# VectorE makes the low part of h in the two 256-token tiles, in place of GpSimd

### What is the reference?

```python
def _attn_ref(r, k, v, w, u):
    for t in range(S):
        kt, vt, rt = (k[:, :, t], v[:, :, t], r[:, :, t])
        cur = np.einsum('bhd,bhe->bhde', u[None] * kt, vt)
        y[:, :, t] = np.einsum('bhd,bhde->bhe', rt, state + cur)
        state = w[None, :, :, None] * state + np.einsum('bhd,bhe->bhde', kt, vt)
    return y

def _moe_ref(x, w_gate, w_val, w_out):
    g = x @ w_gate
    silu = g * (1.0 / (1.0 + np.exp(-g)))
    val = x @ w_val
    return (silu * val @ w_out)

# reference: attention (4 x 768 tokens, 8 heads of 48), then _moe_ref on its
# 3072 x 384 result (d_ff 1536), then RMS norm, gain and the same form again (moe2)
```

### What does the change do?

`AHEAD` is 2, so `t < AHEAD` are the two tiles of 256 tokens, and `POOL_LATER` is 1. In these tiles VectorE subtracts in the slot behind that of the product, before anything else of that slot. GpSimd does the rest as before, and waits before its first subtraction for all 24 of VectorE's.

```diff
@@ VectorE @@
+            def split_h(t, f):
+                n = t * FT + f
+                dve.wait_ge(h_hi_done, n + 1)
+                reach(dve, down_done, n - 2)
+                nc.vector.tensor_tensor(h_lo[:, f % 3, 0:WIDTH[t]], h_raw[:, f % 2, 0:WIDTH[t]], h_hi[:, f % 3, 0:WIDTH[t]].bitcast(F32),
+                                        ALU.subtract).then_inc(h_lo_done, 1)
+
...
             for t in range(TILES1):
                 for s, (kind, f) in enumerate(ORDER):
+                    for i in range(FT):
+                        if t < AHEAD and min(ORDER.index(("val", i)) + POOL_LATER, SLOTS - 1) == s:
+                            split_h(t, i)
                     if kind == "val":
                         product_h(t, f)
                     if s == LAST_VAL and t + 1 < TILES1:
@@ GpSimd @@
             def split_h(t, f):
                 n = t * FT + f
                 pool.wait_ge(h_hi_done, n + 1)
+                if n == AHEAD * FT:
+
+                    pool.wait_ge(h_lo_done, n)
                 reach(pool, down_done, n - 2)
...
-                        if min(ORDER.index(("val", f)) + POOL_LATER, SLOTS - 1) == s:
+                        if t >= AHEAD and min(ORDER.index(("val", f)) + POOL_LATER, SLOTS - 1) == s:
                             split_h(t, f)
```

### Where does the old version spend its time?

One profiled execution on the slowest core, in us unless ns is written; L12 is line 12 of the kernel. 1 busy time (PEld: TensorE's weight loads), 2 busy tenths in 40 slices (PEclk: granted clock), 3 DMA queues, 4 the chain that ended last, 5 costly groups with the idle time before them and its releaser, 6 DMA issues.

```text
span 970.8 us, 23913 instructions
## 1 busy us (share of the span) xinstructions
PE 949.8 (98%) x9426; PEld 789.3 (81%) x9426; DVE 666.2 (69%) x1074; ACT 404.6 (42%) x853; POOL 550.3 (57%) x441
## 2 busy tenths in 40 slices
PE   6989999999999999999999999999999999999998
PEld 4989988888888888888888888778888778888887
DVE  6887667576857756675425967788677799577670
ACT  5544333234333433433343545445633346344423
POOL 7798866566666666466242406688516788211134
PEclk9999999999999999999999999999999999999999
DMA  7654443435434343533242436443154341344201
GB/s 263 243 164 139 142 140 113 162 125 175 176 125 152 135 152 102 191 134 114 84 158 60 174 138 215 141 163 108 48 213 175 130 163 55 103 179 163 82 1 66
DMA packets 51360, 135.12 MB, mean 139 GB/s; under 512 B 7409, under 2 KB 10929, under 8 KB 51249
## 3 DMA queue, kind: packets, MB, share of 16 engines
q1 hardware_dynamic: 51248, 133.58, 39.7%
HBM read 107.30 MB, written 25.17 MB: 136 GB/s over the span
## 4 chain that ended last, share of the span: by engine, by line
PE 82%; POOL 7%; issue 5%; DVE 3%; DMA 1%; ACT 1%; SPq 0%; DVEq 0%; POOLq 0%; ACTq 0%
PE ps_down L954 8%; PE ps_down L955 7%; PE ps_down L956 7%; PE ps_val L954 6%; PE ps_val L955 6%; PE ps_val L956 6%; PE ps_gate L954 6%; PE ps_gate L955 6%; PE ps_gate L956 6%; PE ps_level L1063 4%; PE ps_level L1268 3%; PE ps_level L1270 3%; PE ps_level L1269 3%; PE ps_val L1268 1%; PE ps_val L1270 1%
## 5 line engine op out<-in xcount | busy, mean ns | idle before, releaser
L2068 POOL TENSOR_TENSOR h_lo<-h_raw,h_hi 128x512 fp32r<-128x512 f32 (+1 forms) x84 | 112.3, 1338 | 208.1 <-ACT h_hi L1380 199.3
L954 PE MATMUL ps_down<-h_hi,down_hi 128*128 128x512 f32 (+1 forms) x360 | 135.4, 376 | 0.8 <-POOL h_lo L2068 0.8
L955 PE MATMUL ps_down<-h_hi,down_lo 128*128 128x512 f32 (+1 forms) x360 | 132.6, 368 | 0.0
L956 PE MATMUL ps_down<-h_lo,down_hi 128*128 128x512 f32 (+1 forms) x360 | 132.6, 368 | 0.0
L1667 DVE TENSOR_TENSOR h_raw<-h_raw,ps_val 128x512 f32<-128x512 f32 (+1 forms) x84 | 51.1, 608 | 90.7 <-PE ps_val L956 88.6
L1380 ACT ACTIVATE h_hi<-h_raw 128x512 fp32r<-128x512 f32 (+1 forms) x84 | 48.0, 571 | 139.9 <-DVE h_raw L1667 139.9
L954 PE MATMUL ps_gate<-x_hi,up_weights 128*128 128x512 f32 (+1 forms) x252 | 94.5, 375 | 0.0
L954 PE MATMUL ps_val<-x_hi,up_weights 128*128 128x512 f32 (+1 forms) x249 | 90.4, 363 | 1.7 <-ACT y_last L1426 1.7
L955 PE MATMUL ps_gate<-x_hi,up_weights 128*128 128x512 f32 (+1 forms) x252 | 91.6, 363 | 0.0
L956 PE MATMUL ps_gate<-x_lo,up_weights 128*128 128x512 f32 (+1 forms) x252 | 91.6, 363 | 0.0
L955 PE MATMUL ps_val<-x_hi,up_weights 128*128 128x512 f32 (+1 forms) x249 | 90.1, 362 | 0.0
(11 more groups left out here) (296 smaller groups left out, 2366.2 us busy)
## 6 DMA issues: line engine op xcount, KB each, us to landing
ring<-sums_dram SPq DMA_DIRECT2D x72, 640.0 KB, 4.9
r_block<-in_r_blk_dram SPq DMA_DIRECT2D x22, 768.0 KB, 4.9
chunk_in<-in_a_t_dram SPq DMA_DIRECT2D x24, 512.0 KB, 3.7
chunk_in<-in_a_n_dram SPq DMA_DIRECT2D x22, 384.0 KB, 4.5
sums_dram<-sum_lo SPq DMA_DIRECT2D x24, 320.0 KB, 3.0
staging<-in_weights_dram SPq DMA_DIRECT2D x18, 384.0 KB, 4.0
raw<-in_blocks_dram SPq DMA_DIRECT2D x8, 576.0 KB, 5.9
sums_dram<-sum_hi SPq DMA_DIRECT2D x12, 320.0 KB, 2.4
```

The costliest lines, as they stand in the source:

```text
L954: nc.tensor.matmul(dst, w_hi, x_h, start=first, stop=False)
L955: nc.tensor.matmul(dst, w_lo, x_h, start=False, stop=False)
L956: return nc.tensor.matmul(dst, w_hi, x_l, start=False, stop=last)
L2068: nc.gpsimd.tensor_tensor(h_lo[:, f % 3, 0:WIDTH[t]], h_raw[:, f % 2, 0:WIDTH[t]], h_hi[:, f % 3, 0:WIDTH[t]].bitcast(F32), ALU.subtract). ...
```

### How long did it take before?

| | us |
|---|---|
| time before, median of 3 runs | 972.91 (968.75 to 973.32) |
| profiled execution, its own time | 972.65 |
| its span | 970.8 |
| PE busy in the span | 949.8 (98%) |
| DVE busy | 666.2 (69%) |
| ACT busy | 404.6 (42%) |
| POOL busy | 550.3 (57%) |
| mean granted TensorE clock | 0.993 |

### Did it help?

The kernel now needs 0.97% more time.

The changed kernel took 982.04 us, the median of 4 runs (980.09 to 983.41), beside 972.45 us before (4 runs). The ratio is 1.0097, with a 95% interval of 1.0068 to 1.0125: about 9.6 us slower. The profiled execution took 982.01 us, its span is 980.2 us.

A forecast was written before the change was run, and what follows sets the result against it. TensorE was taken as nearly full in the two 256-token tiles, VectorE and GpSimd both close to being the limit. Gain 2.8 us, loss about 2, net less than 1 us: 972.3 us, range 967.5 to 977.5.

The forecast's parts named there:

- a subtraction costs VectorE as much as the product of the same shape, 0.41 us, 10 us in all: Two 256-token tiles: VectorE's 24 added subtractions each take about as long as its 0.41 us product, about 10 us in all.
- on the path GpSimd's relief brings at most 2.8 us, and nothing else: 26 to 72 us: taking 24 subtractions off GpSimd gains at most the 2.8 us that TensorE waited for GpSimd.
- VectorE has 2.0 us free from 50 to 70 us, and what is beyond that makes later products slip: 50 to 70 us: about five subtractions fill VectorE's free 2.0 us; TensorE's 1.1 us wait grows by 1 to 2.5 us.
- the h copies at the tile's end come behind the x split, but in time: Tile's end: h copies come behind the x split, but TensorE does the next tile's first gate before needing them; no size.
- The strongest way to slower: At most of 24 subtractions VectorE stands for ScalarE's late copy: about 6 us more, 979 us; slower by over 0.5%: 0.22.

### Why was the prediction wrong?

The prediction was 972.3 us, no change to speak of; measured were 982.04 us beside 972.45 before, 1.0% slower (0.7 to 1.25%). The 9.6 us lie above its range, which ended at 977.5.

**The main cause.** VectorE and GpSimd hold each other up when both read SBUF. The change put 24 more such instructions on VectorE. It also took away the waits for `h_hi` that had kept GpSimd's long instructions back at the places where VectorE's products are due. Those products then came late, and TensorE waited for them: from 26 to 76 us it waited 8.4 us for VectorE, after 1.1 us before (26 to 72 us). Making GpSimd wait again at its 24 places (there until VectorE's subtraction was done), with VectorE still making `h_lo`, took the loss from 9.6 to 3.8 us (975.59 beside 971.77 us, ratio 1.0040, 1.0022 to 1.0059). In that kernel VectorE's weight split behind the third product took 0.95 us; in the changed one it took 2.29 us, beside a split on GpSimd that ended 0.82 us before it.

The sum of VectorE's busy time does not decide it; where an instruction grows does. Without the 24 subtractions VectorE was busy 666.1 us in the changed kernel and 666.2 before, so over the whole execution its other instructions lost no more than they had before. In a kernel where VectorE merely waited for `h_hi` at the 24 places they were busy 7.8 us longer, and the time did not grow. And with subtractions of 32 columns the loss stayed whole (981.92 us) although the 24 held VectorE for 12.8 us only, as long as in the kernel with GpSimd held (12.7 us), which lost 3.8.

The Trainium skill, "SBUF — State Buffer", section "Who interferes with whom", has the rule: a VectorE instruction with two SBUF inputs and a GpSimd instruction that reads SBUF share a read interface, and the later one stands for the whole instruction of the other. By that rule the trace agrees: a subtraction of 32 columns, 0.19 us alone, took 1.84 us and ended 0.04 us behind GpSimd's `pair_prod`; of the 24 subtractions of the changed kernel all 16 that started beside a running GpSimd instruction ended 0.28 or 0.29 us behind it, and the 8 others took 0.42 or 0.43 us. VectorE's product, which has one input in PSUM, stayed at 0.41 us in both kernels.

**Step: a subtraction costs VectorE as much as the product of the same shape, 0.41 us, 10 us in all.** This term failed. Both instructions are 128x256 on one engine, but the product reads PSUM and the subtraction reads SBUF twice. Alone it does take 0.42 us. In the changed kernel it took 0.77 us in the mean and 2.06 at the most, 18.5 us in all, and VectorE stood 4.4 us more for `h_hi`: 23 us. The trace of before could have told: on GpSimd the same subtraction took 0.74 us at 61 us and 1.44 at 65 us, beside VectorE's work, and ten of VectorE's 13 weight splits of the first tile started beside a running GpSimd instruction: each of them ended 0.81 or 0.82 us behind it, and the longest took 2.56 us where an undisturbed one takes 0.95. Twenty-four added subtractions on VectorE, from a table and with GpSimd left as it was, cost 5.2 us in the kernel's time by the medians and 6.7 by the ratio (1.0069, 1.0048 to 1.0091). That the width is not the point was shown by the change with 32 of 256 columns in 21 of the 24 subtractions, which was as slow (ratio 1.0104, 1.0073 to 1.0135).

**Step: on the path GpSimd's relief brings at most 2.8 us, and nothing else.** The waits did go, but what else the relief would set going was not asked. GpSimd had stood 3.34 us for the third `h_hi`; without that it started its weight split at 34.99 us in place of 38.21, right beside VectorE's. From the third to the fourth product VectorE then took 7.3 us in place of 4.7. With GpSimd made to wait at its old places almost 6 of the 9.6 us came back: this is the step that cost the most. A part of these 6 us belongs to the step above, as GpSimd then also stood still for the subtractions themselves: ten of the 24 met one of its instructions, in place of 16, and all took 12.7 us in place of 18.5.

**Step: VectorE has 2.0 us free from 50 to 70 us, and what is beyond that makes later products slip.** The direction was right and the place nearly so: with the change in the first tile alone the kernel took 980.68 us (ratio 1.0092, 1.0060 to 1.0123), in the second alone 973.50 (1.0030, 1.0011 to 1.0049). The size was not: TensorE's waits for VectorE's product, which were to grow by one to two and a half microseconds, grew by 5.5 (from 1.1 to 6.6 us), and it began 15 us earlier than the stretch that was looked at. Load is not the whole of it: with three of VectorE's weight splits moved to GpSimd VectorE was as little busy from 30 to 80 us as before the change (41.51 and 41.57 us), and the kernel took 984.23 us.

**Step: the h copies at the tile's end come behind the x split, but in time.** This nearly held: TensorE waited 0.9 us in all for `h_lo`. But the x split itself stood behind GpSimd. Its three instructions at the end of the first tile took 3.5 us, where they had taken 2.05 before and take about 1.3 undisturbed, and TensorE waited 0.7 us for it.

**The strongest way to slower** was named as VectorE standing still for ScalarE's copy, about 6 us more, 979 us. It had the right side and not the right cause. The waits were real, 4.4 us at 9 places, never above 0.5 us, but a kernel with such waits alone was no slower (970.43 us, ratio 0.9981, 0.9964 to 0.9997; its runs had a slightly higher clock, which can hide a microsecond, not six).

**The clock** took a small part at most. In the changed kernel the granted clock was 0.83 from 50 to 60 and from 90 to 100 us, where it was 1.00 in both before. In the second stretch TensorE ran at the lower level, 1.2 GHz, from 94.1 to 97.3 us, with its 256-column matmuls 0.21 us apart in place of 0.12; it had waited 0.9 us at 92.5 and 0.9 us at 90.7. The kernel before had such stretches at other times: 0.94 and 0.89 from 60 to 80 us, and 0.83 from 140 to 150 us, where the changed kernel had 1.00. The missing shares of these stretches are 3.4 us after (10 x 0.17 twice) and 3.4 us before (0.6 + 1.1 + 1.7). So at the end of the two tiles 1.7 us of the delay is clock, and from 30 us on to the end none of it is. Over all runs the mean granted clock was 0.991 with the change and 0.993 without (19 runs), by an estimate about 2 us, whose place in the executions is not known; the kernel with GpSimd held had 0.992, so the clock does not explain what came back there. Another 1.0 us of the 9.4 us between the two profiled spans was there before the first changed instruction, and is no effect of the change.

**What stays open.** With most of GpSimd's long instructions cut short the change still cost 4.8 us, give or take 3 (967.18 us without and 971.94 with it), and 3.8 us were left with GpSimd held. Part of that is the plain time of 24 more instructions (10 us at 0.42) with 4.4 us of waits on VectorE, part is collisions that both kernels still had; in the first of the two about 2.3 us were lost between the third and the fourth product alone. The runs do not split the rest, nor do they say how the parts add up in the second tile.

### What carries over to other kernels?

Before work is moved from GpSimd to VectorE, sort VectorE's instructions by their inputs: those with two inputs in SBUF can each stand until the running GpSimd instruction ends, here up to 1.6 us for a 0.42 us subtraction, and a row of the same shape that reads PSUM is no price for them. Then ask what GpSimd's waits had been good for: an in-order engine that is freed of a wait runs its next, longer instruction in other company. Here 24 waits put back on GpSimd gave back almost 6 of 9.6 us.

### What did the runs show of the hardware that was not expected?

- The time of a short VectorE instruction with two SBUF inputs hardly depends on its width beside a busy GpSimd: 21 subtractions of 32 columns took 0.51 us in the mean, 24 of 256 columns 0.77, while alone they take 0.19 and 0.42. What sets it is the end of the GpSimd instruction that it meets: the wide ones ended 0.28 or 0.29 us behind it in all 16 cases of the changed kernel, the narrow ones about 0.05 us behind it in all 14.
- The hold goes both ways. GpSimd's `pair_prod` takes 1.81 us undisturbed and took 2.57 us in the changed kernel where a VectorE weight split of 0.94 us ran in its first half.
- VectorE waited 0.48 us for `h_hi` at nine of the 24 places, those where nothing stood between the product and the subtraction: ScalarE's 0.42 us copy and the two handoffs around it. With such gaps alone in VectorE's order the kernel was not seen to be slower.
